# Reordered loads, clearings, own products and start of a fused linear-attention, expert and max-MLP kernel

**Profile.** One profiled execution on the slowest core, in us unless ns is written; L12 is line 12 of the kernel. 1 busy time (PEld: TensorE's weight loads), 2 busy tenths in 40 slices (PEclk: granted clock), 3 DMA queues, 4 the chain that ended last, 5 costly groups with the idle time before them and its releaser, 6 DMA issues.

```text
span 739.4 us, 12962 instructions
## 1 busy us (share of the span) xinstructions
PE 706.0 (95%) x4870; PEld 634.1 (86%) x4870; DVE 409.4 (55%) x607; ACT 280.6 (38%) x589; POOL 131.9 (18%) x141
## 2 busy tenths in 40 slices
PE   6899999996799999999999999999999999999995
PEld 6788888885699999999999988888988988889875
DVE  7799999998666666554554545324233243242331
ACT  3355555566366565454354443112022021120110
POOL 5545344530522210000000000010100200201102
PEclk9899999998899999999999999999999999999998
DMA  9967767831575754432433400010000100100001
GB/s 182 206 144 147 148 145 153 205 74 35 151 229 171 214 162 128 138 119 86 128 115 98 128 22 1 1 42 1 21 23 1 43 1 1 43 1 22 23 0 43
DMA packets 148679, 66.44 MB, mean 90 GB/s; under 512 B 119560, under 2 KB 146320, under 8 KB 148624
## 3 DMA queue, kind: packets, MB, share of 16 engines
q1 hardware_dynamic: 131024, 51.13, 27.1%
q0 software_dynamic: 3072, 9.54, 4.1%
q10 hardware_dynamic: 14528, 5.03, 2.6%
HBM read 56.14 MB, written 9.54 MB: 89 GB/s over the span
## 4 chain that ended last, share of the span: by engine, by line
PE 88%; DVE 4%; issue 2%; SPq 2%; DMA 1%; POOL 1%; ACT 0%; DVEq 0%; POOLq 0%
PE bank L1429 13%; PE bank L1431 13%; PE bank L1430 13%; PE score_banks L1429 7%; PE score_banks L1431 7%; PE score_banks L1430 7%; PE turn_banks L1429 3%; PE turn_banks L1431 3%; PE turn_banks L1430 3%; PE bank L1518 3%; PE bank L1552 2%; PE score_banks L1476 2%; PE turn_banks L1463 2%; PE bank L1534 2%; PE bank L1548 2%
## 5 line engine op out<-in xcount | busy, mean ns | idle before, releaser
L672 POOL DMA_INDIRECT out_dram<-o_put,slot_tok x24 | 25.2, 1050 | 438.8 <-DVE o_put L1399 438.8
L1429 PE MATMUL bank<-hh,w2h 128*128 128x432 f32 x192 | 68.9, 359 | 0.0
L1430 PE MATMUL bank<-hl,w2h 128*128 128x432 f32 x192 | 68.7, 358 | 0.0
L1431 PE MATMUL bank<-hh,w2l 128*128 128x432 f32 x192 | 68.7, 358 | 0.0
L1350 DVE SCALAR_TENSOR_TENSOR hl<-score_banks,hh 128x432 fp32r<-128x432 f32 x48 | 29.2, 608 | 65.9 <-ACT hh L883 65.0
L934 ACT CAST gh<-g 128x512 fp32r<-128x512 f32 x36 | 22.4, 621 | 106.7 <-PE bank L1431 60.7
L1429 PE MATMUL score_banks<-xh,w1h 128*128 128x432 f32 x144 | 52.8, 366 | 0.3 <-issue 0.3
L883 ACT ACTIVATE hh<-score_banks 128x432 fp32r<-128x432 f32 x48 | 25.5, 532 | 71.6 <-PE score_banks L1431 71.6
L1430 PE MATMUL score_banks<-xl,w1h 128*128 128x432 f32 x144 | 51.5, 358 | 0.0
L1431 PE MATMUL score_banks<-xh,w1l 128*128 128x432 f32 x144 | 51.5, 358 | 0.0
L1429 PE MATMUL bank<-moh,gh 128*128 128x384 f32 x144 | 48.7, 338 | 0.9 <-DVE gl L1417 0.9
(11 more groups left out here) (230 smaller groups left out, 1758.7 us busy)
## 6 DMA issues: line engine op xcount, KB each, us to landing
w_raw<-in_moe_w_dram SPq DMA_DIRECT2D x77, 384.0 KB
raw_w<-in_w_dram SPq DMA_DIRECT2D x32, 144.0 KB, 3.0
raw_r<-in_r_dram SPq DMA_DIRECT2D x32, 144.0 KB, 3.4
vals<-in_v_dram SPq DMA_DIRECT2D x32, 144.0 KB, 2.7
x_tokens<-x_rows ACTq DMA_DIRECT2D x32, 144.0 KB, 2.8
raw_k<-in_k_dram SPq DMA_DIRECT2D x30, 144.0 KB, 3.5
w_raw<-in_moe_w_out_dram SPq DMA_DIRECT2D x3, 384.0 KB
w_more<-in_moe_w_dram SPq DMA_DIRECT2D x2, 384.0 KB
```

The lines of the kernel that those rows point to most:

```text
L672: pool.indirect_dma_start(out=out, out_offset=bass.IndirectOffsetOnAxis(ap=slot_tok[:, n:n + 1], axis=0), in_=o_put[:, n % SB, :], in_offs ...
L1429: pe.matmul(dst, sh, mh_, start=first, stop=False)
L1430: pe.matmul(dst, sh, ml_, start=False, stop=False)
L1431: return pe.matmul(dst, sl_, mh_, start=False, stop=last)
```

**Starting point.**

| | us |
|---|---|
| profiled execution, its own time | 741.24 |
| its span, first to last instruction | 739.4 |
| attention steps (first scores at 13.59 to last `mix_state`, begun at 174.12) | about 161 |
| list (177.4 to 187.7) and first four gathers (to 197.69) | about 20 |
| slots and last part, first product at 199.04 to the end | 540 |
| busy PE / DVE / ACT / POOL | 706.0 / 409.4 / 280.6 / 131.9 |

**Computes.**

```
state = 0                                  # attention, for each batch and head
for t in range(S):
    cur   = (u * k[t]) outer v[t]
    y[t]  = r[t] @ (state + cur)
    state = w[t][:, None] * state + k[t] outer v[t]
x = y laid out as (N, 384)
idx = argmax(normalised(x) @ normalised(emb).T / tau)      # experts
x[n] = softmax weight of idx * (relu(x[n] @ w1[idx]) @ w2[idx])
h = max(x @ m1, x @ m2, x @ m3)            # last part
out = h @ w_out
```

**Modification.** What it does, part by part:

1. **Loads.** k of step 0 moves from ACT's queue to SP's, and SP issues in the order w0 k0 r0 w1 k1 v0 u r1 w2 v1 k2 r2 v2, then as before.
2. **Clearings.** The clearing of `score` moves from DVE to POOL (behind the first floor); `emb_cols` becomes a wider tile `to_rows`, cleared on POOL, which holds for each pair a permuted identity (96 columns) beside the embeddings (8).
3. **Token rows.** `rows_of` makes one product with 104 columns for each chunk, in place of a transpose and a product with 8 columns; in the last step 96 columns.
4. **Start.** PE warms with 30 products in place of 36, and turns k and r of step 0 ahead of the embeddings.
5. **Own products.** DVE sums them after `keys_of` instead of ahead of it; in step 0 `own_of(1)` moves behind `prefix_of(1)`, and the making of `earlier` to the last step. POOL's u wait moves, and `own_times_u(1)` goes ahead of `own_values`, `own_diagonal(1)` ahead of the products of step 2. The search for the largest expert is spread over three steps.
6. **List.** One sum goes straight to int32 and a copy (L1250) and `minus_tok` go; the token number is multiplied into a new tile `high_tok` (24x24); `low_hot` is built on DVE by 3 operations over 6 tiles each in place of 18 over one; ACT's two passes are interleaved; PE takes DVE's 18 first, then ACT's 6.
7. **Slot loads.** SP waits for the fourth gather before it issues the slots' first weight loads.

```diff
-    START_WARM, NEXT_WARM, LIST_WARM, TILE_WARM = 36, 10, 24, 6
+    START_WARM, NEXT_WARM, LIST_WARM, TILE_WARM = 30, 10, 24, 6
-    emb_cols = sb("emb_cols", [P, 2, PAIRS, E])
+    to_rows = sb("to_rows", [P, 2, PAIRS, PW + E])
 # SP
+            sp.wait_ge(gathered[(reach(0) - 1) % XG], 16)
             for i in range(PEEL):
                 slot(i, i < SWITCH)
 # POOL
+            pool.memset(to_rows[:, :, :, :].rearrange("q x p e -> q (x p e)"), 0.0).then_inc(rows_clear, 1)
             first_prefixes(0)
+            pool.memset(score[:, 0].rearrange("q c i t -> q (c i t)"), 0.0).then_inc(score_clear, 1)
+            pool.wait_ge(pads, 3)
             pool.wait_ge(prefix_ok, 1)
             own_products(0)
             first_prefixes(1)
+            pool.wait_ge(u_in, 16)
             own_times_u(0)
             own_products(1)
+            own_times_u(1)
             own_values()
-            own_times_u(1)
+            pool.wait_ge(prefix_ok, 2)
+            own_diagonal(1)
 # ACT
-            for i in range(2):
-                act.dma_start(raw["k"][:, 0, :, i, 0:D], k[0, i]...).then_inc(raw_in["k"][0], 16)
+            for x in range(2):
+                for i in range(2):
+                    rows = slice(64 * (i ^ x), 64 * (i ^ x) + D)
+                    act.copy(to_rows[rows, x, :, D * i:D * (i + 1)], ident[rows, rows]...)
 # DVE, steps
                 mask(n, 0)
-                if n == 0:
-                    own_of(0)
-                elif n + 1 < ALL:
-                    own_of(n + 1)
                 if n + 1 < ALL:
                     keys_of(n + 1)
...
+                if n == 0:
+                    own_of(0)
+                elif n + 1 < ALL:
+                    own_of(n + 1)
                 mask(n, 1)
-                if n == 0:
-                    own_of(1)
-                    dve.tensor_scalar(earlier[:, :], later[:, 0, :], -1.0, None, ALU.add)
                 if n + 1 < ALL:
                     prefix_of(n + 1)
...
+                if n == 0:
+                    own_of(1)
                 carry(n)
 # DVE, list
-            for m in range(NT - BY_ACT):
-                dve.tensor_scalar(low_tok[:, m, :], iota_low[:, :], low[:, m:m + 1], tok_no[:, m:m + 1],
-                                  ALU.is_equal, ALU.mult).then_inc(low_made, 1)
+            for x in range(GROUPS):
+                some = slice(BY_DVE * x, BY_DVE * (x + 1))
+                dve.tensor_tensor(low_hot[:, some, :], low[:, some].unsqueeze(2).broadcast_to([P, BY_DVE, P]),
+                                  iota_low[:, :].unsqueeze(1).broadcast_to([P, BY_DVE, P]), ALU.is_equal)
 # PE
                 for c in range(HALF):
-                    ins = pe.transpose(dst[:, c * P:(c + 1) * P], x_cols[:, h, c], ident[:, :])
-                if n + 1 < ALL:
-                    for c in range(HALF):
-                        at = HALF * P + c * E
-                        ins = pe.matmul(dst[:, at:at + E], x_cols[:, h, c], emb_cols[:, h, p, :], ...)
+                    if n + 1 < ALL:
+                        ins = pe.matmul(bank[7][:, c * (PW + E):(c + 1) * (PW + E)], x_cols[:, h, c],
+                                        to_rows[:, h, p, :], start=True, stop=True)
-            embeddings()
             turn_raw(0, "k")
             turn_raw(0, "r")
+            embeddings()
             turn_raw(1, "w")
```

More of the change, by code:

```diff
@@ new lines, in _ @@
+            load_v(0)
+            sp.wait_ge(cleared_u, 1)
+            sp.dma_start(u_row[:, :, 0:D], u.rearrange("(o h) d -> o h d", o=1).broadcast_to([P, H, D])
+                         ).then_inc(u_in, 16)
+            load(1, "r", r)
+            load_w(2)
+            load_v(1)
+            load(2, "k", k)
+            load(2, "r", r)
+            load_v(2)
+            for n in range(3, ALL):
+                load_w(n)
+                load(n, "k", k)
+                load(n, "r", r)
+                load_v(n)
@@ L1148, in _ @@
                     add_last_dots()
+                    dve.tensor_scalar(earlier[:, :], later[:, 0, :], -1.0, None, ALU.add).then_inc(earlier_ok, 1)
                     low_chunk(0, 3)
```

194 lines of the change are left out of this document (106 added, 88 removed).

**Predicted.** TensorE and its round to DVE for `key_s` were taken to bound the steps, with all gains ahead of 199 us. 5.5 + 5.2 - 0.55 + 0.4 + 2.1 = 12.65 us saved gave 728.3 us, range 723.5 to 735.5.

**Effect.**

| | before | after |
|---|---|---|
| median of the runs, us | 741.23 (740.39 to 743.51, 4 runs) | 729.80 (729.74 to 729.90, 4 runs) |
| profiled execution / its span, us | 741.24 / 739.4 | 729.77 / 728.0 |
| `keys_of(2)` starts | 33.79 | 28.92 |
| `keys_of(15)` starts | 161.93 | 153.14 |
| `slot_tok` starts | 187.68 | 178.34 |

What follows compares the result with a forecast made beforehand.

Steps and rivals of the forecast that it cites:

- Start: Stretch up to `keys_of(2)`: earlier `mix_state` (3.0 us) plus recovered clock, less 0.3, saves 5.5 us.
- The clock part: Start: TensorE's idle 2.59 us ahead of `mix_state` lowered its clock; filling it returns 2.8 of 3.4 us at most.
- The 0.75 us for ACT: Start: gain on ACT from no longer issuing the k loads, taken as 0.75 us, between 0 and 1.28.
- Steps: Attention steps: period falls from 9.73 to 9.45 us, 13 periods, saving 5.2 us.
- The second half saves nothing: Token rows in each step: the second half starts where it did, since the r turn waits for the later mask.
- End: Last two steps: DVE alone leads, `own_of(15)` pushes what follows by 0.66, search returns 0.1; lost 0.55 us.
- List: DVE is done 1.7 us earlier, but ACT's operations and PE's products let only 0.4 us through.
- Gathers: Fourth gather shares with two weight loads; holding these back cuts 4.35 us to 2.20, saving 2.1.
- the first (clock in the start): Rival: the start keeps its lowered clock and saves 2.7 us in place of 5.5; 731.1 us, chance 0.20.
- the wide products at 1.17 us: Rival in the token rows: six 104-column instructions cost 1.17 us, steps lose 5.4; 738.8 us, chance 0.08.
- the fourth: Rival: the change doesn't do what it says, loads no earlier, DVE's order gains nothing; 739 to 741, chance 0.03.
- the slower rival: Rival: new waits lower the clock in the attention steps; from the third such step the kernel is slower, chance 0.05.

Runs made afterwards that it cites:

- the added products: Kernel before with 40 small products on ones added on TensorE ahead of `mix_state(0)`; 739.68 us against 740.15, ratio 0.9994.
- the start filled: Kernel after with 14 small products added ahead of the w turn of step 1 and 30 ahead of `scores(0, 0)`; 730.12 us against 729.80.

**Why the prediction was right, point by point.**

**Start, 4.87 in place of 5.5.** The clock part held: the added products show that the idle time of 2.59 us had lowered it, and what that costs. The step "DVE's second `own_of` with its wait of 1.42 for POOL and `earlier` stood ahead of it" named one of two moves that each suffice, and in the change as made it is the one that can be spared: put back, these operations lose nothing, while POOL's order, which the prediction only named as something beside the scan, gives 4.04 us on its own. That the start came out near its number is in part luck. The 0.75 us for ACT were nothing: the table load did come earlier, but the squares then waited for `tau`, as ACT's row after shows,

```profile
4.62 0.52 ACT L798 ACTIVATE squares<-emb_in 8x384 f32<-8x384 f32 x1 [1.25 <-DMA tau_col<-in_moe_tau_dram]
```

and the first scan starts at 7.59 in both kernels. `keys_of(1)` at 16.55 was missed by the 1.42 us of PE at the lowered clock. `mix_state(0)` is only 0.8 late all the same (24.57 against 23.8), since the scan takes 2.37 us where the prediction had put 2.8, so that `carry` is 0.7 late (23.33). And PE was itself the last bound there, back to back since the r turn at 20.44: with DVE's old order `state` is ready 0.3 us earlier and `mix_state(0)` still starts at 24.55.

**Steps, 3.92 in place of 5.2.** The ordinary period of 9.45 was met by luck, by two errors that nearly cancel: the products with 104 columns cost 125 ns an instruction, not 98 (0.75 us for the first half; the saving is 0.23, not 0.38), and the loss of 0.10 at `carry` didn't occur: it started 4.34 us behind the keys (81.22 - 76.88), where it was 4.30 before, and with the old rows back the period is 9.73 again, as before the change. "The second half saves nothing" was right, and the order of part 5 is its cause, at 0.25 us a step. "Alike in all steps" was wrong: the three long periods are the missing 1.2 us. In the first of them POOL's product stands beside the scan:

```profile
30.96 1.41 POOL L613 TENSOR_TENSOR rku<-rku,u_row 128x576 f32<-128x576 f32 x1
31.55 2.44 DVE L1029 TENSOR_TENSOR_SCAN products<-decay,fore_set 128x774 f32<-128x774 f32 x1
...
35.05 0.87 PE L1585 MATMUL bank<-rec_s,state 64*64 64x128 f32 x20 [0.56 <-DVE state L1087]
```

The scan takes 2.44 in place of 1.77, and PE waits 0.56 us. The runs bear this out: with GpSimd's old order, and with the start filled, POOL's product ends before or within 0.1 us of that scan's start, the scan takes 1.77 and the period is 9.45 and 9.47. The other two long periods each have 0.43 us of idle time on DVE that the profile lays to no wait, one ahead of a scan at 83.96, one ahead of the keys at 134.21; the second is missing in the run with DVE's old order of step 0, though nothing in that step was changed. Their cause stays open.

**End, -0.85 in place of -0.55.** Here a sentence failed: `earlier` and the last search part don't fall in idle time. DVE's idle time ahead of the last dots is no spare time, but the flag's way back: it ends 1.72 us behind the flag's last operation in both kernels (167.59 + 0.14 and 1.72 make 169.45), though the view names TensorE's dots:

```profile
167.59 0.14 DVE L1160 CAST bad_i<-bad 1x1 int32<-1x1 f32 x1
169.45 0.21 DVE L1127 TENSOR_TENSOR dots<-score_banks,dots 128x48 f32<-128x48 f32 x1 [1.72 <-PE score_banks L1611]
```

What stands ahead of the flag is on the path. It gave 0.35 us at the last dots when moved, and nothing behind them. The 0.66 for `own_of(15)` was right.

**List, 1.40 in place of 0.4.** The term that was mis-sized is the share of DVE's saving that ACT and PE would let through. The saving of 1.7 on DVE was right, and most of it came through. ACT's six tiles end at 176.78, ahead of DVE's third group at 177.76 (175.07 + 2.69), and six products on PE need 0.31 to 0.34 us, so nothing was left to wait for at the end:

```profile
176.94 0.34 PE L1664 MATMUL turn_banks<-high_tok,low_hot 128*128 128x24 f16 x6 [0.46 <-DVE low_hot L1309]
177.81 0.33 PE L1664 MATMUL turn_banks<-high_tok,low_hot 128*128 128x24 f16 x6 [0.53 <-DVE low_hot L1309]
177.99 0.31 PE L1667 MATMUL turn_banks<-high_tok,low_hot 128*128 128x24 f16 x6
```

**Gathers, 2.21 in place of 2.1**: right in mechanism and size. The held-back loads cost PE nothing. **Loads at nothing**: right. Of the rivals, the first (clock in the start) and the wide products at 1.17 us didn't come. Of the fourth, "the loads land no earlier, DVE's order gains nothing", the first half came, and the second in so far as DVE's order could be spared; its time didn't come, because GpSimd's order alone removes the idle time too. From 40 to 160 us the clock was 1.00, so the slower rival didn't either.

**What to carry to other kernels.**

Where one engine waits for another in a start-up, look at the order on the *other* engine; here exchanging what stood there was enough, in the kernel before, to bring `keys_of(2)` forward by 4 us, 2.5 of it by the earlier `mix_state(0)` and the rest behind it, where TensorE's clock stayed full; 2.9 us of it are left in the median. Try a move alone in the old kernel and take it alone out of the new one before you name it the cause: out of the kernel after, the same exchange is worth 0.7. Moving an operation out from ahead of a wait moves it ahead of the next one: price the move at both places, in the ordinary step and in the one with extra work, which may want different orders. And follow a gain to the end of the kernel: four of the experiments here were earlier by 0.3 to 4 us in the middle and gave part or all of it back at a later wait.

**What was not expected of the hardware.**

- In these traces a full f32 product with 104 columns and 128x128 stationary takes 108 to 125 ns an instruction (0.65 and 0.75 us for six), a product with 8 columns 98 ns: from 8 to 104 columns only 10 to 27 ns more. A product is two such instructions, 0.22 to 0.25 us, a transpose of the same tile one of 0.11 to 0.13 us (0.33 and 0.39 us for three). The Trainium skill, TensorE: Matmul & The Clock Gate, section Terms, has the transpose mode four times faster for FP32; here the transpose is twice as fast as the product, and no run has the two with equal columns.
- Of a DVE scan and a GpSimd product that overlap, the one that starts second is stretched, by nearly the overlap, and the first keeps its time. Scans that start second take 1.99 to 3.04 us in place of 1.77 (before: POOL's product from 22.69, the scan from 22.83 for 2.90); products that start second take 2.75 to 2.88 in place of 1.41 (GpSimd's old order in the kernel after: the scan from 20.39 for 1.88, the product from 20.60 for 2.88). A clearing on GpSimd, beside the scan at 10.46 us for its first 0.5 us, left it at 1.77. The Trainium skill, GPSIMD Engine Reference, section Specifications, speaks of contention with DVE; the trace agrees for products and shows none for this clearing.
- From the end of the operation that writes the flag, which the kernel reads back for a branch, to DVE's next operation pass 1.72 us in both kernels. With other DVE work between the two, 0.49 us of idle time are left.
